# Attention and two feed-forward layers in one kernel: first layer written out without a loop, second layer in 9 blocks of 512 tokens

## What was changed

Layer 1: the loops of all engines over the block pairs become Python loops, so that all 16 blocks stand in the program one after the other. Layer 2: nine blocks of 512 tokens in place of sixteen of 288; eight of them are in a loop of four passes, the last is written out. Each step still has 12 + 12 matmuls, now 512 columns wide. `h` goes in turn through four PSUM banks (the two of before and the two that the attention used), and the rows of the second layer's `x` and `g` tiles have a pitch of 528 words instead of being dense. To make room, most tiles of layer 1 are placed at fixed offsets in one arena, and layer 2 puts its `x`, `bent` and output tiles over them.

```diff
+T2 = 512
+PITCH2 = T2 + 16
+BLOCKS2 = TOKENS // T2
+NEED2 = -(-T2 // T)
...
+        g2_hi = sb("g2_hi", [P, GRING, PITCH2], F32R)
+        g2_lo = sb("g2_lo", [P, GRING, PITCH2], F32R)
...
+        x2_hi = [at("x2_hi_0", ATT_AT, [P, KT, PITCH2], F32R), at("x2_hi_1", X_AT, [P, KT, PITCH2], F32R)]
+        x2_lo = [at("x2_lo_0", ATT_AT + KT * PITCH2, [P, KT, PITCH2], F32R), at("x2_lo_1", X_AT + KT * PITCH2, [P, KT, PITCH2], F32R)]
+        bent2 = at("bent2", BENT2_AT, [P, 2, T2])
+        out2_sb = at("out2_sb", OUT2_AT, [P, KT, T2])
...
+        WIDTH = {1: T, 2: T2}
+
+        def h_bank(j, layer):
+
+            return [h_ps[:, 0], h_ps[:, 1], score_ps, att_ps][j % (2 if layer == 1 else 4)]
...
             pair(0, first=True)
-            with sp.Fori(1, BATCH - 1) as b:
+            for b in range(1, BATCH - 1):
                 pair(b)
...
-                        last = nc.tensor.matmul(acc_ps[:, m, 0:T], w[:, j, m * P:(m + 1) * P], g[:, j % GRING, :],
+                        last = nc.tensor.matmul(acc_ps[:, m, 0:WIDTH[layer]], w[:, j, m * P:(m + 1) * P], g[:, j % GRING, 0:WIDTH[layer]],
...
-            with pe.Fori(1, BATCH - 1) as b:
+            for b in range(1, BATCH - 1):
                 block_body(2 * b, 0, 1, att=2 * b + 1)
                 block_body(2 * b + 1, 1, 1, att=2 * b + 2, att_b=b + 1)
             block_body(BLOCKS - 2, 0, 1, att=BLOCKS - 1)
             block_body(BLOCKS - 1, 1, 1, switch=True)
 
             pe.wait_ge(w_split, 2 * NW - 2)
-            with pe.Fori(BATCH, 2 * BATCH - 1) as b:
+            with pe.Fori(BATCH, BATCH + BLOCKS2 // 2) as b:
                 block_body(2 * b, 0, 2)
                 block_body(2 * b + 1, 1, 2)
-            block_body(2 * BLOCKS - 2, 0, 2)
-            block_body(2 * BLOCKS - 1, 1, 2, last=True)
+            block_body(BLOCKS + BLOCKS2 - 1, 0, 2, last=True)
...
-    nc = bacc.Bacc("TRN2", target_bir_lowering=False, num_devices=1)
+    nc = bacc.Bacc("TRN2", target_bir_lowering=False, num_devices=1, dynamic_dma_scratch_size=1024)
```

More of the change, by code:

```diff
@@ L77 @@
 HI_HI, HI_LO, LO_HI = [0, 1], [2, 3], [3, 2]
+X_AT = KRAW + VRAW
+G_AT = X_AT + 4 * KT * T
+BENT_AT = G_AT + 2 * GRING * T
+ATT_AT = BENT_AT + 2 * T
+KD_AT = ATT_AT + PAIRS * T
+VS_AT = KD_AT + PAIRS * 2 * KEYS
+V_AT = VS_AT + VTILES * DH
+PT_AT = V_AT + 3 * PAIRS * P
+TAIL_AT = PT_AT + 2 * PRING * T
+TAILT_AT = TAIL_AT + CHUNKS * 2 * PAIRS * TAIL
+PROB_AT = TAILT_AT + 2 * T
+ARENA = PROB_AT + CHUNKS * HEADS * KEYS
+BENT2_AT = ATT_AT + 2 * KT * PITCH2
+OUT2_AT = BENT2_AT + 2 * T2
+assert OUT2_AT + KT * T2 <= ARENA and 2 * KT * PITCH2 <= 4 * KT * T
 SCORE_SCALE = 1.0 / (DH ** 0.5) / POOL
@@ L123, in build, with at @@
         own_tail = sb("own_tail", [P, 2, 2, 2])
+        arena = sb("arena", [P, ARENA])
+        base = nc.lookup_mloc(arena.name).addr
+        def at(name, words, shape, dt=F32):
+            return nc.alloc_sbuf_tensor_at(name, shape, dt, offset=base + 4 * words)
+        stage = at("stage", 0, [P, KRAW + VRAW])
+        x_hi = at("x_hi", X_AT, [P, 2, KT, T], F32R)
+        x_lo = at("x_lo", X_AT + 2 * KT * T, [P, 2, KT, T], F32R)
+        g_hi = at("g_hi", G_AT, [P, GRING, T], F32R)
+        g_lo = at("g_lo", G_AT + GRING * T, [P, GRING, T], F32R)
+        bent = at("bent", BENT_AT, [P, 2, T])
+        q_sb = at("q_sb", ATT_AT, [P, PAIRS, T])
+        k_diag = at("k_diag", KD_AT, [P, PAIRS, 2 * KEYS])
+        v_sum = at("v_sum", VS_AT, [P, VTILES, DH])
+        v_hi = at("v_hi", V_AT, [P, PAIRS, P], F32R)
+        v_lo = at("v_lo", V_AT + PAIRS * P, [P, PAIRS, P], F32R)
+        v_tail = at("v_tail", V_AT + 2 * PAIRS * P, [P, PAIRS, P], F32R)
+        probT_hi = at("probT_hi", PT_AT, [P, PRING, T], F32R)
+        probT_lo = at("probT_lo", PT_AT + PRING * T, [P, PRING, T], F32R)
+        prob_tail = at("prob_tail", TAIL_AT, [P, CHUNKS, 2 * PAIRS * TAIL])
+        tailT = at("tailT", TAILT_AT, [P, 2, T], F32R)
+        prob = at("prob", PROB_AT, [P, CHUNKS, GROUPS, HG * KEYS])
+        x2_hi = [at("x2_hi_0", ATT_AT, [P, KT, PITCH2], F32R), at("x2_hi_1", X_AT, [P, KT, PITCH2], F32R)]
+        x2_lo = [at("x2_lo_0", ATT_AT + KT * PITCH2, [P, KT, PITCH2], F32R), at("x2_lo_1", X_AT + KT * PITCH2, [P, KT, PITCH2], F32R)]
+        bent2 = at("bent2", BENT2_AT, [P, 2, T2])
+        out2_sb = at("out2_sb", OUT2_AT, [P, KT, T2])
         h_ps = psum("h_ps", [P, 2, 512])
@@ L257, in load_w, with store_out, load_x2_first, load_x2_next @@
                 sp.dma_start(w_stage(i), w_dram(layer, i)).then_inc(w_loaded[i % 2], 16)
-            def store_out(blk, first, dst):
+            def store_out(blk):
                 sp.wait_ge(acc_read_act, 2 * blk + 2)
                 sp.wait_ge(acc_read_dve, 2 * blk + 2)
[L263 to L270, removed]
+                sp.dma_start(x2T_v[:, :, bass.ds(blk * T, T)], out_sb[:]).then_inc(out_stored, 16)
+            def load_x2_first():
+                sp.wait_ge(x1_split, PAIRS * BLOCKS)
+                sp.wait_ge(out_stored, PRIME + 16 * NEED2)
+                sp.dma_start(x2_lo[0][:].bitcast(F32)[:, :, 0:T2], x2T_v[:, :, 0:T2]).then_inc(x2_loaded, 16)
+            def load_x2_next(blk, par):
+                sp.wait_ge(h_done, FT * blk)
+                sp.wait_ge(out_stored, PRIME + 16 * BLOCKS)
+                sp.dma_start(x2_lo[1 - par][:].bitcast(F32)[:, :, 0:T2],
+                             x2T_v[:, :, bass.ds((blk + 1 - BLOCKS) * T2, T2)]).then_inc(x2_loaded, 16)
+            def store_y(blk):
+                sp.wait_ge(acc_read_act, 2 * blk + 2)
+                sp.wait_ge(acc_read_dve, 2 * blk + 2)
+                sp.dma_start(yT_v[:, :, bass.ds((blk - BLOCKS) * T2, T2)], out2_sb[:]).then_inc(out_stored, 16)
             sp.sem_inc(out_stored, PRIME)
@@ L313, in pair @@
                     load_v_tail(b + 1)
-                store_out(blk, 0, x2T_v)
+                store_out(blk)
                 if not tail:
@@ L321, in pair @@
                     load_w(2, 1)
-                    load_x2(BLOCKS, 0)
+                    load_x2_first()
                     for i in range(2, NW):
@@ L325, in pair @@
                         load_w(2, i)
-                store_out(blk + 1, 0, x2T_v)
+                store_out(blk + 1)
             pair(0, first=True)
-            with sp.Fori(1, BATCH - 1) as b:
+            for b in range(1, BATCH - 1):
                 pair(b)
             pair(BATCH - 1, tail=True)
[L333 to L342, removed]
+            with sp.Fori(BATCH, BATCH + BLOCKS2 // 2) as b:
+                load_x2_next(2 * b, 0)
+                store_y(2 * b)
+                load_x2_next(2 * b + 1, 1)
+                store_y(2 * b + 1)
+            store_y(BLOCKS + BLOCKS2 - 1)
+            sp.wait_ge(out_stored, PRIME + 16 * (BLOCKS + BLOCKS2))
         @block.gpsimd
@@ L374, in normalise @@
             def normalise(n, c):
-                if not (isinstance(n, int) and n == 0):
+                if n > 0:
                     pool.wait_ge(turned, TURNS * (n - 1) + TAIL_TURN + 1)
@@ L425, in _ @@
             split_w(1, 7)
-            with pool.Fori(2, BLOCKS) as n:
+            for n in range(2, BLOCKS):
                 for c in range(CHUNKS):
@@ L434, in _, with first_product, second_product @@
         def _(pe):
-            def first_product(j, par):
-                ops = [(win_hi, x_hi), (win_hi, x_lo), (win_lo, x_hi)]
+            def first_product(j, par, layer=1):
+                xh, xl = (x_hi[:, par], x_lo[:, par]) if layer == 1 else (x2_hi[par], x2_lo[par])
+                ops = [(win_hi, xh), (win_hi, xl), (win_lo, xh)]
                 for c in range(KT):
                     for i, (w, x) in enumerate(ops):
-                        last = nc.tensor.matmul(h_ps[:, j % 2, 0:T], w[:, c, j * P:(j + 1) * P], x[:, par, c, :],
+                        last = nc.tensor.matmul(h_bank(j, layer)[:, 0:WIDTH[layer]], w[:, c, j * P:(j + 1) * P], x[:, c, 0:WIDTH[layer]],
                                                 start=(c == 0 and i == 0), stop=(c == KT - 1 and i == 2))
                 last.then_inc(h_done, 1)
-            def second_product(j):
-                ops = [(wout_hi, g_hi), (wout_hi, g_lo), (wout_lo, g_hi)]
+            def second_product(j, layer):
+                gh, gl = (g_hi, g_lo) if layer == 1 else (g2_hi, g2_lo)
+                ops = [(wout_hi, gh), (wout_hi, gl), (wout_lo, gh)]
                 for m in range(KT):
                     for i, (w, g) in enumerate(ops):
-                        last = nc.tensor.matmul(acc_ps[:, m, 0:T], w[:, j, m * P:(m + 1) * P], g[:, j % GRING, :],
+                        last = nc.tensor.matmul(acc_ps[:, m, 0:WIDTH[layer]], w[:, j, m * P:(m + 1) * P], g[:, j % GRING, 0:WIDTH[layer]],
                                                 start=(j == 0 and i == 0), stop=(j == FT - 1 and i == 2))
@@ L541, in block_body @@
                         pe.wait_ge(turn_split, TURNS * att + 4)
-                    second_product(s)
+                    second_product(s, layer)
```

(65 more changed lines are left out.)

29 lines of the change are left out of this document (6 added, 23 removed).

## The program it belongs to

```python
# attention: q, k, v are (8, 8, 576, 64); keys and values are pooled by 8, to 72 per head
k_p = k.reshape(B, H, Sp, pool, D).mean(axis=3)
v_p = v.reshape(B, H, Sp, pool, D).mean(axis=3)
scores = scale * np.matmul(q, k_p.transpose(0, 1, 3, 2))
scores = scores - np.max(scores, axis=-1, keepdims=True)
attn = np.exp(scores)
attn = attn / (np.sum(attn, axis=-1, keepdims=True) + 1e-09)
x = np.matmul(attn, v_p)                     # then rearranged to (4608, 512)
# layer 1: w_in (512, 2048), w_out (2048, 512)
h = x @ w_in
g = np.where(h >= 1, h, np.where(h <= -1, 0.0, (h + 1) ** 2 / 4.0))
x = g @ w_out
# layer 2: weights of the same shapes
h = x @ w_in
y = (h - np.tanh(h)) @ w_out
```

## Where the time went without the edit

| what | value |
|---|---|
| time, median of 3 runs | 1860.79 us (1859.31 to 1861.76) |
| time of the profiled execution | 1861.54 us |
| its span in the profile | 1859.8 us |
| mean granted TensorE clock | 0.978 |
| TensorE (PE) busy | 1768.9 us, 95%, 13168 matmuls |
| VectorE (DVE) busy | 914.9 us, 49% |
| ScalarE (ACT) busy | 584.4 us, 31% |
| GpSimd (POOL) busy | 160.5 us, 9% |
| chain that ended last | PE 86%, DVE 7%, issue 3%, ACT 2%, DMA 1% |

### Profiler output for the unedited kernel

One profiled execution on the slowest core, in us unless ns is written; L12 is line 12 of the kernel. 1 busy time (PEld: TensorE's weight loads), 2 busy tenths in 40 slices (PEclk: granted clock), 3 DMA queues, 4 the chain that ended last, 5 costly groups with the idle time before them and its releaser, 6 DMA issues.

```text
span 1859.8 us, 32948 instructions
## 1 busy us (share of the span) xinstructions
PE 1768.9 (95%) x13168; PEld 1757.0 (94%) x13168; DVE 914.9 (49%) x1997; ACT 584.4 (31%) x1393; POOL 160.5 (9%) x136
## 2 busy tenths in 40 slices
PE   4999998989979989989999999999999999999999
PEld 4999997989979989989999999999999999999999
DVE  6585764754846746747654333333333333333332
ACT  3533332332323323323334332222223222232322
POOL 4610011001001100100013400000000000000000
PEclk8999998999989989989999999999999999999999
DMA  5411102011110110121004200000000000000000
GB/s 173 154 38 62 38 14 75 25 52 37 38 62 14 37 62 21 31 69 31 14 14 139 94 27 26 25 25 16 9 25 25 25 25 25 25 25 25 26 14 14
DMA packets 55008, 78.03 MB, mean 42 GB/s; under 512 B 3712, under 2 KB 36480, under 8 KB 54912
## 3 DMA queue, kind: packets, MB, share of 16 engines
q1 hardware_dynamic: 54912, 76.56, 12.8%
HBM read 57.67 MB, written 18.87 MB: 41 GB/s over the span
## 4 chain that ended last, share of the span: by engine, by line
PE 86%; DVE 7%; issue 3%; ACT 2%; DMA 1%; POOL 0%; ACTq 0%; DVEq 0%; SPq 0%
PE acc_ps L449 40%; PE h_ps L440 40%; PE score_ps L464 2%; PE score_ps L484 1%; DVE bent L762 1%; DVE v_sum L803 1%; DVE h_ps L767 1%; DVE g_lo L755 1%; PE att_ps L476 1%; DVE v_tail L825 1%; DVE row_sum L846 1%; DVE row_max L831 1%; ACT prob L645 1%; ACT bent L626 0%; ACT g_hi L634 0%
## 5 line engine op out<-in xcount | busy, mean ns | idle before, releaser
L449 PE MATMUL acc_ps<-g_hi,wout_hi 128*128 128x288 f32 x2048 | 618.7, 302 | 27.3 <-issue 18.7
L440 PE MATMUL h_ps<-x_hi,win_hi 128*128 128x288 f32 x2048 | 614.7, 300 | 16.2 <-DVE g_lo L755 12.1
L449 PE MATMUL acc_ps<-g_hi,wout_lo 128*128 128x288 f32 x2048 | 607.0, 296 | 20.0 <-issue 20.0
L440 PE MATMUL h_ps<-x_lo,win_hi 128*128 128x288 f32 x2048 | 607.4, 297 | 0.0
L449 PE MATMUL acc_ps<-g_lo,wout_hi 128*128 128x288 f32 x2048 | 605.8, 296 | 0.0
L440 PE MATMUL h_ps<-x_hi,win_lo 128*128 128x288 f32 x2048 | 605.4, 296 | 0.0
L449 PEld LDWEIGHTS acc_ps<-g_hi,wout_hi 128*128 128x128 f32 x2048 | 387.8, 189 | 30.9 <-issue 25.4
L449 PEld LDWEIGHTS acc_ps<-g_hi,wout_lo 128*128 128x128 f32 x2048 | 387.5, 189 | 21.7 <-issue 21.7
L440 PEld LDWEIGHTS h_ps<-x_hi,win_hi 128*128 128x128 f32 x2048 | 386.9, 189 | 21.5 <-DVE g_lo L755 16.8
L449 PEld LDWEIGHTS acc_ps<-g_lo,wout_hi 128*128 128x128 f32 x2048 | 388.0, 189 | 0.0
L440 PEld LDWEIGHTS h_ps<-x_hi,win_lo 128*128 128x128 f32 x2048 | 387.9, 189 | 0.0
(11 more groups left out here) (97 smaller groups left out, 928.5 us busy)
## 6 DMA issues: line engine op xcount, KB each, us to landing
stage<-kT SPq DMA_DIRECT2D x16, 576.0 KB, 5.8
q_sb<-qT SPq DMA_DIRECT2D x16, 576.0 KB, 3.9
x2T_scratch<-prob SPq DMA_DIRECT2D x16, 576.0 KB, 4.8
x_lo<-x2T_scratch SPq DMA_DIRECT2D x16, 576.0 KB, 4.5
yT<-prob SPq DMA_DIRECT2D x16, 576.0 KB, 3.2
stage<-v SPq DMA_DIRECT2D x8, 1024.0 KB, 8.9
stage<-w_in SPq DMA_DIRECT2D x8, 1024.0 KB, 5.0
stage<-w_out SPq DMA_DIRECT2D x8, 1024.0 KB, 5.3
```

What stands on the lines that cost most here:

```text
L440: last = nc.tensor.matmul(h_ps[:, j % 2, 0:T], w[:, c, j * P:(j + 1) * P], x[:, par, c, :], start=(c == 0 and i == 0), stop=(c == KT - 1 a ...
L449: last = nc.tensor.matmul(acc_ps[:, m, 0:T], w[:, j, m * P:(m + 1) * P], g[:, j % GRING, :], start=(j == 0 and i == 0), stop=(j == FT - 1 ...
```

## Forecast, written ahead of the run

TensorE was taken to bound both layers. From 1861 us, 55 us for layer 1's jumps and 66 us for layer 2's wider matmuls came off and 3 us for the end were added: 1743 us, range 1718 to 1785.

## On the chip

The kernel now needs 2.6% less time.

The changed kernel takes 1811.89 us (median of 4 runs, 1808.79 to 1814.49), against 1860.7 us for the kernel before in the same comparison: ratio 0.9738, 95% interval 0.9726 to 0.975, 49 us faster. The prediction said 1743 us, 118 us faster.

The account below looks back on a forecast made before the run.

Parts of the forecast that it names:

- 5 x 11 = 55 us: Layer 1: five dips at the loop's jumps back, about 11 us each, all go when written out, 55 us less.
- 217 ns for a matmul of 512 columns: Layer 2: the 13 ns over 288 columns' time, probably weight load, are mostly covered at 512 columns: about 217 ns each.
- 66 us less: Layer 2: 3456 matmuls of 512 columns take 750 us where 6144 of 288 took 816 us.
- the prediction's own second case: Layer 2: if the 13 ns stay per matmul, it takes 783 us, 33 us less.
- 640 of 640 us busy: Layer 2 before the change: TensorE busy 640.00 of 640 us at full clock, with no hole like layer 1's.
- longer last copies and store: End of the kernel: the last copies and store grow with the block, 3 us more.
- The change of layers: Between layer 1 and layer 2: stays as it is, no time added or saved.
- The strongest way to be slower: Surplus grows to 24 ns (818 us, no gain) and instruction fetches stall at 16 block ends: about 1880 us; slower 0.02.

## Afterwards

### Why the prediction was wrong

The time came out at 1811.9 us, 49 us below the 1860.7 us before; forecast were 1743 us, with a range down to 1718 and up to 1785. The direction was right. In layer 1 the loop over pairs of blocks was written out, in layer 2 nine blocks of 512 columns replaced sixteen of 288. Of the two gains that were added up, the one in the first layer came, and the one in the second did not come at all.

**The main cause of the measured gain: the five jumps back of the first layer's loop are gone.** Before, TensorE stood still twice at each (4.45 and 4.36 us at the one near 541 us) while its instructions were loaded again, and from 543 us on it was granted the lower of its two clocks, 1.2 GHz, for 13.7 us. A pair of blocks took 129.9 us in the loop and takes 118.0 us written out, and block 14 begins 59.7 us earlier. Predicted were 5 x 11 = 55 us. With layer 1 written out and nothing else changed, the part up to layer 2 became 56.7 us shorter. This step of the prediction held.

**The step that failed most: 217 ns for a matmul of 512 columns.** The prediction saw 132.8 ns for 288 columns, 13 ns more than 288/2.4, and exactly 288/1.2 at the lower clock, and concluded that the surplus was something, probably the weight load, that wider matmuls would cover. The term "66 us less" was sized by it. Measured: 231.7 ns in the kernel, 18 ns over 512/2.4. Nothing was covered. In a program of matmuls only, with the other engines idle, it was 231.3 ns, so it is no contention. With half the weight columns, whose load takes 134 ns in place of 188, it was 230.1 ns, and with one weight tile throughout 231.3 ns, so neither the length of the load nor the change of weights makes it; each matmul had its load in every stage, and a fixed cost of the load is not excluded. In that program the surplus was 12.5 ns at 288 columns and 13.3 at 512 with dense rows, but 12.6, 15.3 and 18.0 ns at 288, 384 and 512 with rows 528 words apart as in the kernel. So some 13 ns stayed for each matmul, the prediction's own second case (783 us for layer 2, 33 us less), and the rest came with the width as the rows lay; laying them dense in the kernel gave back only 0.6 ns. 3456 matmuls x 14.7 ns (231.7 - 217) are 51 us of the 66. What is left of the gain, without the jumps below, is 16 blocks x 51.04 us minus 9 blocks x 88.99 us = 15.7 us, and two kernels that differ only in the second layer's blocks, neither with a hole, measured 1802.95 and 1789.35 us, 13.6 us. That the surplus is nil at the lower clock could not tell the cases apart: at 512 columns too the starts are then 0.43 us apart, which is 512/1.2 with nothing added, and yet 18 ns stand at the full clock. What makes the surplus stays open. The Trainium skill, on the page "TensorE: Matmul & The Clock Gate", section "Back-to-back issue gap", gives N/2.4 + 2.5 ns at the full clock for an isolated gap between matmuls of N columns; an estimate by it is 215.8 ns for 512 columns and 122.5 ns for 288. For these float32r matmuls the measurements do not agree with it: 231.3 and 132.5 ns.

**The step that was missing: the second layer's loop got holes of its own, 19.0 us.** The prediction read that this loop ran 640 of 640 us busy and kept that for the time after. But the loop was spared by its place in the instruction memory only. TensorE's instructions come from memory in pieces of 16 KB, 256 instructions, and the trace has each load. The loop is 6.16 pieces long. Before, its first pass had six loads, and then TensorE loaded nothing for 631 us. Writing out layer 1 moved the loop so that its first pass had seven, and every pass loaded everything again, with two holes and a stretch of lower clock at each jump: 7.4, 6.0 and 5.6 us. Three measurements show it. With layer 1 written out and the second layer exactly as before, its loop lost 43.3 us at six jumps, and the kernel took 1849.6 us. With 100 idle instructions more at the very start the same kernel took 1802.95 us. The changed kernel with those 100 instructions took 1789.35 us, and without them but with its second loop written out as well 1791.12 us, against 1811.89. That the loop's place decides it is shown; that a loop over six borders fits because seven pieces and one loaded ahead are eight is only an inference, and no other length or shift was run. The Trainium skill, on the page "Runtime: NRT & Kernel Launch", section "Instruction fetch mechanics", says that a taken branch out of the present window forces a load before execution can go on; by that rule, the holes agree. It gives TensorE's instruction memory as 128 KiB in blocks of 16 KiB, which is eight and would suit the inference; it also says that there are only two lines and no gain from locality, and with that the loop that ran six passes without a load does not agree.

**Small terms.** For the longer last copies and store 3 us were added; from the last matmul to the end it is 1.5 us more (5.8 against 4.3). The change of layers, taken as unchanged, gave 1.5 us back, and 1.2 us more by where the line between the layers is drawn.

**The strongest way to be slower** had the surplus as a rate (24 ns at 512 columns, no gain) together with stalls at 16 block ends in straight code. The surplus came out between the cases, 18 ns, and with the 19.0 us of the jumps the second layer did end without a gain. The stalls in straight code did not come: nine blocks of layer 2 and sixteen of layer 1 in a line have no instruction hole, with as many loads (82) as the kernel before had in all (83). Stalls came where the code still jumps.

Put together: layer 2 was to give 66 us and gave 15.7 - 19.0 + 2.7 = -0.6 us by the traces. The traces' gain is 52.9 us, 65 us short of the forecast 118: 67 us of it in layer 2 (the matmul's 14.7 ns are 51 of them and the jumps 19, less what the change of layers gave), while layer 1 and the tail came within 2 us of the forecast each. The other 4 us to the shortfall of 69 us in the medians are the distance of the profiled executions from their medians.

### What to carry to other kernels

A surplus per instruction should be measured at the new width, with the rows laid as the kernel will lay them, before wider instructions are counted on; one width, even at two clocks, doesn't tell what will stay (13 ns at 288 columns became 18 at 512). A loop of some thousand TensorE instructions may run free of holes or lose 6 to 12 us at each jump back, by its place alone, so any change of the code ahead of it can move its time: the count of instruction loads on the page (68 against 121 here) and holes ended by "issue" at the pass ends show it. Either write it out or try it with a hundred instructions more ahead of it.

### What the runs showed of the hardware

- Whether TensorE's loop of 1576 instructions is loaded again in every pass depends on its place against the borders of its pieces of 256 instructions (16 KB): 100 instructions ahead of it changed 1849.6 us to 1802.95 us and 121 instruction loads to 68.
- A jump back that has to be loaded makes two holes, not one: before the first instruction (2.5 us of idle time at the first jump in the changed kernel), and again eight matmuls, 16 instructions, on (2.6 us). In all three loops here the second hole comes at that distance, and by the places of the loads the next border lies near it; a loop with its first border elsewhere and reloaded was not run. At each such jump the granted clock falls to the lower of the two levels (1.2 GHz): for 13.7 us with holes of 4.5 and 4.4 us, for 3.4 to 10.2 us with shorter ones.
- float32r matmuls back to back with 128x128 weights start 111.7 ns apart at 160 columns, 132.5 at 288, 175.3 at 384 and 231.3 at 512, with rows 528 words apart (at 288 also with dense rows), and at 512 and 288 alike with VectorE and ScalarE busy in PSUM. From 288 to 512 columns this is 0.44 ns a column, (231.3 - 132.5)/224; with rows laid dense at 512 words it is 0.42, (226.7 - 132.5)/224, near the 0.417 of 1/2.4. In the kernel dense rows gave 231.1 ns.
- Straight code costs no holes here: with both layers written out 82 pieces are loaded one by one beside the data, and TensorE is busy 540.00 of 540 us in the second layer.
